# Top-32 search of a third score tile by half-row maxima and minima, with the softmax sums moved to the end of the round

## The edit

Tile 2 is no longer searched as a whole row. At the start of a round VectorE takes the elementwise maximum and minimum of the tile's two halves into two half-rows, and searches these as the other tiles are searched: seven steps on the larger, three on the smaller. In round 0 the chain of tile 2 still comes first, alone. The addition of the sums and the inverses of the round before, which stood in the middle of the last steps of a round from round 3 on, now stand behind the round's last instruction in every round. A fill of unused places in `top` by GpSimd is gone.

```diff
--- before.py
+++ after.py
@@ -61,11 +61,9 @@
 NEXT_ROUND = {"under2": 2, "exp0": 2, "exp1": 4, "exp2": 4}
 RECTIFY_AT = 8
 STEPS = ("scalars", "under0", "under1", "under2", "exp0", "exp1", "exp2")
-INVERSE_AT = 5
-LATE_SUMS = 2
 DIFFERENCES = (1, 1, 0, 0, 1, 1, 2, 2)
 TOP_BUFS = 3
-CHAIN_STEPS = CHAIN * GROUP + SMALL_CHAIN * FOLDED
+CHAIN_STEPS = (CHAIN + SMALL_CHAIN) * GROUP
 
 TOKENS = BATCH * SEQ
 D = HEADS * HEAD
@@ -505,7 +503,8 @@
             fall = hb("fall", [P, FOLDED, HALF])
             upper = hb("upper", [P, FOLD_BUFS, FOLDED, HALF])
             lower = hb("lower", [P, FOLD_BUFS, FOLDED, HALF])
-            work = hb("work", [P, SEQ])
+            rest_upper = hb("rest_upper", [P, HALF])
+            rest_lower = hb("rest_lower", [P, HALF])
             top = hb("top", [P, TOP_BUFS, GROUP, TOP_STEP * TOPK])
             smaller = hb("smaller", [P, GROUP, TOPK // 2 + 1])
             kth = hb("kth", [P, TOP_BUFS, GROUP])
@@ -573,6 +572,7 @@
         fold_step = sem("fold_step")
         top_pads_ready = sem("top_pads_ready")
         rest_pads_ready = sem("rest_pads_ready")
+        rest_step = sem("rest_step")
         pair_step = sem("pair_step")
         kth_ready = sem("kth_ready")
         shift_ready = sem("shift_ready")
@@ -752,7 +752,6 @@
         def _(pool):
             nc.gpsimd.memset(q_rest[:, :, :], 0.0).then_inc(rest_pads_ready, 1)
             nc.gpsimd.memset(top[:, :, :, 1:2], HUGE).then_inc(top_pads_ready, 1)
-            nc.gpsimd.memset(top[:, :, FOLDED:GROUP, 3:TOPK + 2:TOP_STEP], -HUGE).then_inc(top_pads_ready, 1)
             nc.gpsimd.memset(sums[:, :, :, 1:2], EPS).then_inc(sum_pads_ready, 1)
 
             def key_differences(r):
@@ -1174,36 +1173,30 @@
                     steps[0] += 1
                     return steps[0]
 
-                def full(k, before):
-                    if k == 0:
-
-                        wait_apart(dve, passed, scores_copied, scored(r, FOLDED))
-                    return select(k, scores[:, r % RING, FOLDED, :] if k < 2 else work[:, :], work[:, :],
-                                  best_eight(r, FOLDED, k // 2), before)
-
-                upper_at, lower_at, full_at = [0] * FOLDED, [0] * FOLDED, 0
-                if r == 0:
-                    for k in range(CHAIN):
-                        full_at = full(k, full_at)
-                for k in range(CHAIN):
-                    if k < 2:
-
-                        wait_apart(dve, passed, fold_step, r * 3 + (1 if k == 0 else 3))
-                    for i in range(FOLDED):
-                        part = upper[:, slot, i, :]
+                halves = [scores[:, r % RING, FOLDED, n * HALF:(n + 1) * HALF] for n in range(2)]
+                wait_apart(dve, passed, scores_copied, scored(r, FOLDED))
+                for part, larger in ((rest_upper, ALU.max), (rest_lower, ALU.min)):
+                    nc.vector.tensor_tensor(part[:, :], halves[0], halves[1], larger).then_inc(rest_step, 1)
+
+                orders = ((FOLDED,), range(FOLDED)) if r == 0 else (range(GROUP),)
+                upper_at, lower_at = [0] * GROUP, [0] * GROUP
+                for order, k in itertools.product(orders, range(CHAIN)):
+                    for i in order:
+                        if k < 2 and i == 0:
+
+                            wait_apart(dve, passed, fold_step, r * 3 + (1 if k == 0 else 3))
+                        if k == 0 and i == FOLDED:
+                            wait_apart(dve, passed, rest_step, r * 2 + 1)
+                        part = upper[:, slot, i, :] if i < FOLDED else rest_upper[:, :]
                         upper_at[i] = select(k, part, part, best_eight(r, i, k // 2), upper_at[i])
-                        if k == INVERSE_AT + 1 and i == 0 and r > LATE_SUMS:
-                            inverses(r - 1)
-                    if r > 0:
-                        full_at = full(k, full_at)
-                    if k == 0:
-
-                        wait_apart(dve, passed, fold_step, r * 3 + 2)
-                    for i in range(FOLDED if k < SMALL_CHAIN else 0):
-                        part = lower[:, slot, i, :]
+                    for i in order if k < SMALL_CHAIN else ():
+                        if k == 0 and i == 0:
+
+                            wait_apart(dve, passed, fold_step, r * 3 + 2)
+                        if k == 0 and i == FOLDED:
+                            wait_apart(dve, passed, rest_step, r * 2 + 2)
+                        part = lower[:, slot, i, :] if i < FOLDED else rest_lower[:, :]
                         lower_at[i] = select(k, part, part, best_eight_lower(r, i, k // 2), lower_at[i])
-                    if k == INVERSE_AT and r > LATE_SUMS:
-                        full_sums(r - 1)
 
                 wait_apart(dve, passed, topk_step, steps[0])
                 pairs = top[:, r % TOP_BUFS, :, 0:TOP_STEP * (TOPK // 2 + 1)]
@@ -1211,11 +1204,11 @@
                                         AX.X, ALU.min).then_inc(pair_step, 1)
                 dve.wait_ge(pair_step, r + 1)
                 nc.vector.tensor_reduce(kth[:, r % TOP_BUFS, :], smaller[:, :, :], AX.X, ALU.max).then_inc(kth_ready, 1)
-                if 1 <= r <= LATE_SUMS:
+                if r >= 1:
                     full_sums(r - 1)
                     inverses(r - 1)
 
-            dve.wait_ge(top_pads_ready, 2)
+            dve.wait_ge(top_pads_ready, 1)
             dve.wait_ge(sum_pads_ready, 1)
             for r in range(ROUNDS):
                 one_round(r)
```

## What the kernel has to compute

```python
# attention: batch 4, 8 heads, 576 positions, head size 64
scores = scale * np.matmul(q, k.transpose(0, 1, 3, 2))
kth = np.partition(scores, -32, axis=-1)[..., -32:-31]
scores = np.where(scores >= kth, scores, -1e9)
scores = scores - np.max(scores, axis=-1, keepdims=True)
attn = np.exp(scores)
attn = attn / (np.sum(attn, axis=-1, keepdims=True) + 1e-9)
x = heads_side_by_side(np.matmul(attn, v))          # 2304 x 512
# dense layer
h = np.maximum(np.maximum(x @ w1, x @ w2), x @ w3)  # 2304 x 768
x = h @ w_out
# 8 experts, each token goes to the one with the best logit
logits = x @ w_gate + modality_bias[modality_id]
h = np.maximum(x[mask] @ e_w1[e], 0.0)              # 512 -> 1024
out[mask] = gate_w[mask, None] * (h @ e_w2[e])
```

## The kernel as it stood

| | value |
|---|---|
| profiled execution: time, span | 940.93 us, 939.3 us |
| busy share of the span: TensorE, VectorE, ScalarE, GpSimd | 95%, 77%, 60%, 66% |
| the same from 40 to 100 us, of 60 us | 52.99, 59.24, 44.09, 57.56 us |
| VectorE, sums of exponentials (L1156), 48 times | mean 153 ns |
| VectorE, inverses (L1161), 48 times | mean 159 ns |
| VectorE waiting at L1156 for ScalarE's exponentials | 8.8 us in all |
| GpSimd waiting at L831 for the inverses | 30.7 us in all |
| a division by GpSimd (L831, three tiles) | starts at 115.37 us, takes 2.19 us |
| the transposes that use it (L1400) | start at 121.25 us |

### Its profile

How to read it: one execution, slowest core, us unless ns; L and a number is a source line. 1 busy time by engine, 2 the same in 40 slices (tenths; PEclk the granted TensorE clock), 3 DMA queues, 4 the chain that set the end, 5 groups by cost and what they waited for, 6 DMA issues and landing times.

```text
span 939.3 us, 17673 instructions
## 1 busy us (share of the span) xinstructions
PE 893.5 (95%) x5132; PEld 690.4 (74%) x5133; DVE 719.3 (77%) x2191; ACT 566.0 (60%) x1274; POOL 618.3 (66%) x592
## 2 busy tenths in 40 slices
PE   5698989999999999999999999999999999999997
PEld 2354958668685777759686786858686898998996
DVE  6999999999999999999999999999803721251211
ACT  3776778678777787778786787766532321332221
POOL 7989888877877798868888778774552421231221
PEclk9799999999999999999999999999999999999999
DMA  8612112321212212121211221111052161116110
GB/s 268 209 46 60 48 47 68 97 83 46 70 47 58 67 49 69 44 72 57 58 57 46 82 59 56 48 37 37 16 157 93 46 225 42 48 36 233 45 56 33
DMA packets 69270, 70.84 MB, mean 75 GB/s; under 512 B 15456, under 2 KB 50560, under 8 KB 69184
## 3 DMA queue, kind: packets, MB, share of 16 engines
q1 hardware_dynamic: 65264, 59.44, 20.9%
q0 software_dynamic: 3920, 10.40, 3.5%
HBM read 59.05 MB, written 10.76 MB: 74 GB/s over the span
## 4 chain that ended last, share of the span: by engine, by line
PE 82%; issue 6%; DVE 5%; ACT 4%; POOL 3%; DMA 0%; SPq 0%; DVEq 0%; POOLq 0%; ACTq 0%
PE m_ps L1443 19%; PE m_ps L1525 11%; PE m_ps L1469 9%; PE o_ps L1416 8%; PE s_ps L1508 8%; PE t_ps L1400 6%; PE m_ps L1457 6%; PE s_ps L1383 4%; PE o_ps L1508 3%; PE s_ps L1378 3%; DVE top L1171 2%; PE t_ps L1378 2%; PE m_ps L1476 2%; PE m_ps L1462 1%; PE t_ps L1497 1%
## 5 line engine op out<-in xcount | busy, mean ns | idle before, releaser
L823 POOL TENSOR_TENSOR scores<-scores,below 128x576 f32<-128x576 f32 x144 | 182.6, 1283 | 90.0 <-ACT below L961 89.6
L1443 PE MATMUL m_ps<-xT,w_sb 128*128 128x192 f32 x1152 | 200.6, 328 | 1.6 <-ACT xT L1003 1.6
L1443 PEld LDWEIGHTS m_ps<-xT,w_sb 128*128 128x128 f32 x1152 | 185.5, 190 | 5.6 <-issue 3.6
L1171 DVE MAX8 top<-upper 128x8 f32<-128x288 f32 x384 | 159.3, 448 | 0.3 <-issue 0.3
L996 ACT COPY probsT<-t_ps 128x384 f32<-128x384 f32 x240 | 106.6, 492 | 38.3 <-PE t_ps L1400 38.3
L1173 DVE MATCH_REPLACE8 upper<-top,upper 128x288 f32<-128x288 f32 x288 | 125.4, 443 | 0.2 <-issue 0.2
L831 POOL TENSOR_SCALAR probs<-probs,inverse 128x576 f32<-128x576 f32 x144 | 105.1, 748 | 30.9 <-DVE inverse L1161 30.7
L1400 PEld LDWEIGHTS t_ps<-ident,probs 128*128 128x128 f32 x720 | 86.1, 141 | 44.8 <-issue 20.7
L1400 PE MATMUL t_ps<-ident,probs 128*128 128x128 f32 x720 | 103.6, 275 | 13.0 <-ACT probsT L996 11.8
L969 ACT ACTIVATE probs<-scores,shift 128x576 f32<-128x576 f32 x144 | 111.9, 784 | 2.3 <-POOL scores L823 1.8
L961 ACT ACTIVATE below<-scores,steep_kth 128x576 bf16<-128x576 f32 x144 | 109.4, 777 | 2.2
(11 more groups left out here) (208 smaller groups left out, 1749.9 us busy)
## 6 DMA issues: line engine op xcount, KB each, us to landing
k_sb<-keys_t SPq DMA_DIRECT2D x48, 288.0 KB, 2.6
v_sb<-values SPq DMA_DIRECT2D x48, 256.0 KB, 2.7
raw<-e_w SPq DMA_DIRECT2D x12, 1024.0 KB, 5.3
maxout_rows<-x_rows SPq DMA_DIRECT2D x18, 256.0 KB, 2.2
q_sb<-queries_t SPq DMA_DIRECT2D x48, 64.0 KB, 2.5
w_sb<-w SPq DMA_DIRECT2D x2, 1536.0 KB, 8.5
q_rest<-queries_t SPq DMA_DIRECT2D x96, 16.0 KB, 2.3
v_sb<-values SPq DMA_DIRECT2D x48, 32.0 KB, 2.6
```

The lines of the kernel that those rows point to most:

```text
L823: nc.gpsimd.tensor_tensor(scores[:, r % RING, i, :], scores[:, r % RING, i, :], below[:, i, :], ALU.subtract).then_inc(masked_ready, 1)
L1171: nc.vector.max(best, src).then_inc(topk_step, 1)
L1443: ins = nc.tensor.matmul(dst[:, a * BLK:(a + 1) * BLK], w_sb[:, w, c, (first + a) * P:(first + a + 1) * P], xT[:, m % 2, c, b % SPAN * BLK ...
```

## Timing with the edit

The kernel needs nearly the same time, 0.25% more.

The changed kernel takes 943.41 us (median of 10 runs, 942.81 to 944.13) where the kernel before takes 941.03 us (10 runs, 940.88 to 941.14) beside it. The ratio is 1.0025, with a 95% interval of 1.0016 to 1.0034: slower by 2.4 us.

The account below looks back on a forecast made before the run. TensorE was taken to bound most rounds and VectorE those before about 117 us. About -1.3 us from faster VectorE and +1.0 us from later GpSimd summed to -0.3 us: 940.8 us, between 939.4 and 943.0 us.

Parts of the forecast that it names:

- the two new elementwise instructions: At each VectorE round's start, the maximum and minimum of tile 2's halves: about 0.4 us each, 0.8 us together.
- a faster VectorE: In the early rounds, shorter VectorE work including round 0's chain was to save about 1.3 us.
- a delayed GpSimd: In the early rounds, GpSimd divides later behind the later inverse, eating most of the gain: about +1.0 us.
- strongest way to the slower side: Later inverse starves TensorE's transposes where it just became the limit, or GpSimd slows the elementwise pair: 943.5 us; slower 0.17.
- Where TensorE and VectorE set the pace: TensorE limits most rounds; before about 117 us VectorE does, at 13.35 us a round, and only there can the change pay.
- VectorE's arithmetic: Early rounds: half-rows save 0.1 to 0.2 us, unshared sums cost some back; net gain 0 to 0.1 us a round.
- Round 0: Tile 2's unshared chain in the first round was to give some 0.7 us more.
- The later inverse: Inverse about 2 us later in the round; around 117 us GpSimd's next work slips 1.4 us, TensorE still finds its probabilities.

## Review

### Why the prediction was wrong

The prediction was 940.8 us, 939.4 to 943.0, no change that matters. Measured were 943.41 us, 2.4 us slower than before.

**The main cause.** The new maximum and minimum read two tiles each on VectorE while GpSimd reads the same memory. The one that starts later waits for the other (a hold). In three of the first nine rounds it is VectorE that waits: its pair of new instructions lost 2.19 us beside a GpSimd subtraction of 1.81 us in round 1, and 0.37 and 0.71 us in rounds 4 and 6, 3.27 us together. In round 4 the pair also started 0.36 us late, for a cause that stays open; a one-input instruction in its place, which was not held, started as late. Against that the eight rounds gained 1.0 us through shorter searches (without holds they would take 106.2 us, 13.00 for round 1, which has no sums before it, and seven of 13.31, where they took 107.17 us before), and round 0 another 0.12 us. 3.27 + 0.36 - 1.0 - 0.12 = 2.5 us; the trace shows 2.58 us at the end of round 8. Shown directly: with the pair of round 1 made by one-input reductions over the same scores, they took 0.76 and 0.75 us instead of 2.06 and 1.04 us beside the same GpSimd instruction, and the round 13.59 instead of 15.20 us.

**The step that failed.** The prediction priced "the two new elementwise instructions, scaled from the 558 ns of 384 elements to 288, about 0.4 us each", and its sum, -1.3 us for a faster VectorE and +1.0 us for a delayed GpSimd, had no term for what GpSimd does to them. Measured, the three are -1.1 us, nothing and 3.27 us in the early rounds, beside the 0.36 us of the late start. Undisturbed the price is right: they start 0.37 us apart. But the row it came from holds three instructions near 700 us, before which VectorE idled 22 us in all; nothing in it says what such an instruction costs beside a GpSimd that is busy 57.56 us of 60. None of the round's other VectorE instructions reads two large tiles, so no row of the kernel before showed the price (MATCH_REPLACE8 names `top` too, but only eight values of it, and none on 288 elements took over 454 ns). The prediction did name the case, as one half of its strongest way to the slower side, with 943.5 us. That this lies 0.1 us from the measured time is luck, since no working led to it. It gave slower only 0.17, and closed the range at 943.0 us. That was too little: in the early rounds GpSimd hardly rests, so a pair is likely to start while it is at work, and three of eight did.

**Where TensorE and VectorE set the pace: right.** The prediction said that the change can act on the time only in the early rounds, up to about 117 us. Before about 130 us the rounds follow VectorE, after it TensorE. With the early rounds as before and the whole change from round 9 on, the kernel took 941.13 us against 941.08 us. In those 39 rounds the pair is held too, eleven times, and so are GpSimd's divisions (about 2.65 instead of 2.19 us for three), and it costs nothing. From the end of round 8 to the end of the program all kernels measured here take 809.5 to 809.8 us, but for the two with half-rows and the sums in the middle of the round, which take 810.0 and 810.2 us; for this no cause was sought.

**VectorE's arithmetic: right.** It said 0 to 0.1 us gained a round. An undisturbed round went from 13.35 to 13.31 us. Of the 1.0 us gained in eight rounds 0.8 us came from rounds 1 to 3 (0.22, 0.22 and 0.35 us), where the late sums are nothing new: round 1 has none ahead of it in either kernel, round 2 has them in both, and in round 3 the kernel before had them behind round 2 and again in the middle. The two parts also fit: the searches and the pair together save 0.22 us (round 2, with late sums in both kernels, went from 13.53 to 13.31 us), and the late sums alone cost 0.17 us a round and 0.95 us in the whole.

**Round 0: too much.** The prediction took 0.7 us for the shorter chain of tile 2, which runs alone there; the round ended 0.12 us earlier. Over all kernels measured it ended at 22.29 to 22.53 us with half-rows and at 22.57 to 22.71 us with a whole row. The chain of the changed kernel there runs through GpSimd's folding until 15.7 us, for which VectorE has to wait however early it is done with tile 2.

**The later inverse: the term was wrong.** The prediction let GpSimd's next work slip by 1.4 us and set 1.0 us aside for it. With the sums moved alone, GpSimd's next subtraction starts 3.03 us after round 7's end where it started 1.84 us after it, a slip of 1.2 us, but TensorE's first long run starts 2.54 us after round 8 ends, 2.55 us in the kernel before: the slip is absorbed. This cost of 1.0 us, which did not come, hid that the sum had no room for the holds: the forecast without it would have been faster still, and farther off.

**A version that beats both.** The sums moved not behind the round's last instructions but between them, where VectorE stands still for about 0.24 and 0.12 us waiting for its own results, with the whole-row search kept: 939.59 us against 941.08 us, every early round 13.22 us. With the half-rows in addition the undisturbed round is 13.00 us, and still the kernel takes 941.78 us, because the holds of the pair cost more than the 0.22 us a round that the half-rows save.

### What to carry to other kernels

Before a two-input elementwise instruction is put on VectorE, look at what GpSimd does at that time: if it is busy, price the instruction with the length of the GpSimd instruction that it may meet, or use a form with one input. Here TENSOR_REDUCE cost 0.3 us more for each instruction and was not held in eight of eight meetings; but 0.6 us for a pair is more than the 0.22 us that the half-rows save in a round, so here the whole-row search stays the better one. Dropping single meetings only moves them. Small dependent work such as sums and inverses belongs into the engine's own gaps (here 0.36 us a round), neither into its full stretch nor behind its last instruction.

### What the runs showed that was not expected

- A held VectorE instruction appears in the trace as a long one, not as a wait: 2.06 us of "busy" for 0.46 us of work. The mean of its group (717 ns beside a median of 459 ns) gives it away, and the table of waits doesn't. Idle time put down to "issue" is another thing: the first instruction of round 4's pair has 0.32 us of it, and so has the one-input instruction in its place, which is not held.
- Where the pair is held in the early rounds, the executions of one kernel scatter more: 942.81 to 944.13 us for the changed kernel, 940.88 to 941.14 us for the one before, 940.95 to 941.32 us with the change from round 9 on.
- Two waits in front of a round's first MAX8 instead of one, both long met, cost 0.11 us a round behind a short instruction (0.23 instead of 0.12 us from start to start), 1.0 us in the kernel. With the second wait put behind a 0.4 us MAX8 the cost was gone.
- The meetings of two engines are sensitive: a whole-row search in two rounds removed 2.2 us of holds in round 1 and brought up to 1.6 us in round 2 and 1.3 us in round 6, which had 0 and 0.7 us.
